# Dense products of a linear-attention and experts kernel: plain float32 on four 32-column tiles of the array, in place of three products of split halves

### What is the reference?

```python
# stage 1, for each batch and head
state = alpha[t][:, None] * state + outer(k[t], v[t])
y[t] = q[t] @ state
# stage 2: x is y as 3072 tokens x 384
xn = x / sqrt(mean(x * x) + 1e-6) * rms_g
g = xn @ w_gate                      # 384 x 1536
x = (g * sigmoid(g) * (xn @ w_val)) @ w_out      # 1536 x 384
# stage 3
e = argmax(x @ w_gate2)              # 8 experts
out = softmax_at_e * sigmoid(x @ w_output_gate)[e] * (relu(x @ w1[e]) @ w2[e])   # 384 x 1024 x 384
```

### What does the change do?

Each dense product becomes one plain float32 product, issued as four matmuls that each use 32 columns of the array (32 of the 128 outputs), and that differ in their weights and stream the same columns. The split halves, the instructions and semaphores that made them, and the landing buffers are gone: weights are loaded to where TensorE reads them, and one copy or product writes each activation. Narrow slots compute their hidden values in the wide slots' layout, so their transposes (L1348) go too. The stages of the attention are moved to other chunks of the step, with the last transpose of tokens now after the first `w_out` product.

```diff
-        def passes(w_hi, w_lo, x_hi, x_lo):
-            return (w_hi, x_hi), (w_hi, x_lo), (w_lo, x_hi)
+        def tiled_product(pe, to, rows, weights, moving, start, stop):
+            for tile in COLUMN_TILES:
+                mm = pe.matmul(to[tile, rows], weights(tile), moving, start=start, stop=stop)
+            return mm
...
             if i == 0:
-                at = ((2, 4, 6), (7, 9, 11))
+                at = ((2, 4, 6), (7, 10, AFTER))
...
             else:
-                at = ((1, 2, 3), (5, 6, 7), (9, 10, 11))
+                at = ((1, 3, 5), (5, 7, 9), (9, 11, AFTER))
...
                     if first and k % PIECE == 0:
-                        pe.wait_ge(piece_lo, 2 * (k // PIECE) + w + 1)
+                        pe.wait_ge(piece_in[2 * (k // PIECE) + w], 16)
                     for kc in range(KC):
-                        for n, (wp, xp) in enumerate(passes(wgv_hi, wgv_lo, xnt_hi, xnt_lo)):
-                            mm = pe.matmul(gv_bank(k)[w][:, cols], wp[:, w, k, kc, :], xp[:, h, kc, cols],
-                                           start=(kc == 0 and n == 0), stop=(kc == KC - 1 and n == 2))
+                        mm = tiled_product(pe, gv_bank(k)[w], cols, lambda tile: wgv[:, w, k, kc, tile], xnt[:, h, kc, cols],
+                                           start=(kc == 0), stop=(kc == KC - 1))
...
-                    if t == 0 and k in (0, FC - 2, FC - 1):
-                        pe.wait_ge(hid_ready, FC * i + max(k + 1, FC - 2))
-                    for n, (hp, wp) in enumerate(passes(hidden(hid_hi, i), hidden(hid_lo, i), wo_hi, wo_lo)):
-                        mm = pe.matmul(to[:, 0:WIDE], hp[:, k, P * t:P * t + P], wp[:, k, :],
-                                       start=(k == 0 and n == 0), stop=(k == FC - 1 and n == 2))
+                    if t == 0 and k == FC - 1:
+                        pe.wait_ge(h_ready, FC * i + FC)
+                    mm = tiled_product(pe, to, slice(0, WIDE),
+                                       lambda tile: hid[:, k, P * t + tile.start:P * t + tile.stop], wo_sb[:, k, :],
+                                       start=(k == 0), stop=(k == FC - 1))
...
             for t in range(SIZES[i]):
                 project(t)
+                if t == 0:
+                    for (b, c), _ in STAGES[i].get(AFTER, ()):
+                        pe_turn_x(pe, b, c)
...
-                pool.wait_ge(hid_hi_ready, FC * i + k + 1)
-                pool.tensor_tensor(hidden(hid_lo, i)[:, k, cols], h32[:, k % 2, cols], hidden(hid_hi, i)[:, k, cols].bitcast(F32),
-                                   ALU.subtract)\
-                    .then_inc(hid_ready, 1)
...
+                def hidden(s):
+                    n = P * tiles_of(s)
+                    pe.wait_ge(rt_copied, s + 1)
+                    pe.wait_ge(w1_in[s % RAW], 16 * (s // RAW + 1))
                     for f in range(EC):
...
+                        for k in range(KC):
+                            mm = tiled_product(pe, eh_b[f // 2], slice(at, at + n), lambda tile: w1_ring[:, s % RAW, f, k, tile],
+                                               rows_t[:, k, 0:n], start=(k == 0), stop=(k == KC - 1))
...
-                        for n, (hp, wp) in enumerate(passes(eh_hi, eh_lo, w2_hi[:, s % 2], w2_lo[:, s % RAW])):
-                            mm = pe.matmul(ey_b[o % 2][:, 0:DM], hp[:, s % 2, k, P * t:P * t + P], wp[:, k, :],
-                                           start=(k == 0 and n == 0), stop=(k == EC - 1 and n == 2))
+                        mm = tiled_product(pe, ey_b[o % 2], slice(0, DM),
+                                           lambda tile: eh[:, s % 2, k, P * t + tile.start:P * t + tile.stop],
+                                           w2_ring[:, s % RAW, k, :], start=(k == 0), stop=(k == EC - 1))
```

More of the change, by code:

```diff
@@ L245, in shared @@
             return made
[L248 to L259, removed]
+        FREE_ROWS = 3 * STEP_T * DM + 4 * STEP_N + WIDE
+        (wgv, _, zeros, turned_too, kept), (w1_ring, w2_ring) = shared(
+            [("wgv", [P, 2, FC, KC, P], F32), ("wgv_rest", [P, RAW * (EC * KC * P + EC * DM) - 2 * FC * KC * P - FREE_ROWS], F32),
+             ("zeros", [P, WIDE], F32), ("turned_too", [P, 3, STEP_T, DM], F32), ("kept", [P, 4, STEP_N], F32)],
+            [("w1_ring", [P, RAW, EC, KC, P], F32), ("w2_ring", [P, RAW, EC, DM], F32)])
+        xnt = sb("xnt", [P, 2, KC, STEP_N])
+        sig = sb("sig", [P, 2, STEP_N])
+        second_masked = sb("second_masked", [P, 2, PAIRS, P])
         attention, routing = shared(
@@ L277, in build @@
         (unit, vals, khat, qhat, whole, inv_whole, kt, masked, state, sprime, xn, rms_sb, wr_sb) = attention
-        (rows, is_row, rows_t_hi, rows_t_lo, tiles_in, tiles_cum, rank, first_col, pos, prow, nth, col, start, pos_i, row_i,
+        (rows, is_row, rows_t, tiles_in, tiles_cum, rank, first_col, pos, prow, nth, col, start, pos_i, row_i,
          full_i, full_pairs, full_cum, taken, taken_at, so_far, first_end, first_e) = routing
[L282 to L291, removed]
+        (wo_sb, hid), expert = shared(
+            [("wo_sb", [P, FC, WIDE], F32), ("hid", [P, FC, STEP_N], F32)],
+            [("eh", [P, 2, EC, SLOT], F32), ("ey", [P, EY_RING, DM], F32), ("in_col", [P, UNITS, COLS_LEFT], F32R),
              ("pairs_end", [P, SLOTS, EXPERTS], F32), ("singles_end", [P, SLOTS, EXPERTS], F32),
@@ L296, in build @@
             + [("singles_at", [P, 1], F32), ("spare", [P, 1], F32)])
-        wo_hi, wo_lo, hid_hi, hid_lo = projection
-        (w2_hi, eh_hi, eh_lo, hn, ey, in_col, pairs_end, singles_end, pair_e, single_e, tiles_i, tiles, pairs, single, left,
+        (eh, ey, in_col, pairs_end, singles_end, pair_e, single_e, tiles_i, tiles, pairs, single, left,
          pairs_cum, single_cum, pair_at, jump, moved, singles_at, spare) = expert
@@ L371, in build @@
         SCORES, VALUES, TURN = range(3)
+        AFTER = FC
         def stages(i):
             if i == 0:
-                at = ((2, 4, 6), (7, 9, 11))
+                at = ((2, 4, 6), (7, 10, AFTER))
             elif SIZES[i + 1] == 2:
-                at = ((1, 3, 5), (7, 9, 11))
+                at = ((1, 4, 7), (7, 10, AFTER))
             elif SIZES[i] == 2:
-                at = ((0, 1, 3), (4, 5, 7), (8, 9, 11))
+                at = ((0, 2, 4), (4, 6, 8), (8, 11, AFTER))
             else:
-                at = ((1, 2, 3), (5, 6, 7), (9, 10, 11))
-            return {k: (units_ahead(i)[n], stage) for n, ks in enumerate(at) for stage, k in enumerate(ks)}
+                at = ((1, 3, 5), (5, 7, 9), (9, 11, AFTER))
+            found = {}
+            for n, ks in enumerate(at):
+                for stage, k in enumerate(ks):
+                    found.setdefault(k, []).append((units_ahead(i)[n], stage))
+            return found
         STAGES = [stages(i) for i in range(STEPS - 1)] + [{}]
-        ROUTER_AT = {4: (0, 1), 5: (2, 3)}
+        ROUTER_AT = {5: (0, 1), 6: (2, 3)}
         FOLD_AT = 8
[L388 to L391, removed]
         def put_off(i, b, c):
@@ L632, in act_router_out @@
             act.wait_ge(router_in_place, 1)
[L633 to L640, removed]
+            act.activation(wo_sb[:, :, DM:], router_rows_b[:, 0:FC * 2 * EXPERTS].rearrange("p (f e) -> p f e", f=FC),
+                           ACT.Copy).then_inc(router_out, 1)
         def act_gates(act, i):
@@ L666, in act_step @@
                 act.activation(sig[:, k % 2, cols], gv_bank(k)[0][:, cols], ACT.Sigmoid).then_inc(sig_ready, 1)
-                if k:
-                    upper(k - 1)
                 if k == 1 and not first:
                     act_gates(act, i - 1)
-                if first and k == ROUTER_SPLIT_AT:
-                    act_router_hi(act)
-                if first and k in PIECE_AT:
-                    act_piece(act, PIECE_AT[k])
-                if k in STAGES[i]:
-                    (b, c), stage = STAGES[i][k]
+                for (b, c), stage in STAGES[i].get(k, ()):
                     if stage == SCORES:
@@ L687, in act_step @@
                     act_router_out(act)
-            upper(FC - 1)
-            if first:
-                for n in LAST_PIECES:
-                    act_piece(act, n)
             if i < STEPS - 1:
@@ L694, in act_step @@
                     act_y1(act, i, t)
+                    if t == 0:
+                        for (b, c), _ in STAGES[i].get(AFTER, ()):
+                            act_x(act, b, c)
         def two_pairs(of, s):
@@ L858, in dve_step @@
                 dve.wait_ge(gs_done, n)
-                if not (first and k < 2):
-                    dve.wait_ge(hid_ready, n - 2)
-                dve.tensor_tensor(h32[:, k % 2, cols], gv_bank(k)[1][:, cols], sig[:, k % 2, cols], ALU.mult)\
+                dve.tensor_tensor(hid[:, k, cols], gv_bank(k)[1][:, cols], sig[:, k % 2, cols], ALU.mult)\
                    .then_inc(h_ready, 1)
@@ L868, in dve_step @@
                     early_work[k]()
```

(222 more changed lines are left out.)

153 lines of the change are left out of this document (18 added, 135 removed).

### Where does the old version spend its time?

The page is one execution under the profiler, slowest core; times in us unless marked ns, Lnnn a source line. Parts: engine busy times, 40 slices in busy tenths (PEclk is TensorE's granted clock), DMA queues, the critical chain, the costliest instruction groups (busy, mean ns, idle before and its releaser), DMA issues.

```text
span 864.5 us, 21584 instructions
## 1 busy us (share of the span) xinstructions
PE 848.3 (98%) x9400; PEld 821.1 (95%) x9400; DVE 526.6 (61%) x1099; ACT 325.4 (38%) x569; POOL 276.7 (32%) x290
## 2 busy tenths in 40 slices
PE   6999999999999999999999999999999999999997
PEld 5889999999999999999999999999999999999997
DVE  6785829456347437518607507659777857767762
ACT  3453313223123213213303312255465746555732
POOL 2452424424315315404604402320242324233301
PEclk9999999999999999999999999999999999999999
DMA  6941212203103102202201000193576748666720
GB/s 236 367 141 46 67 47 75 85 11 102 48 10 108 51 1 84 84 1 76 74 20 39 2 1 29 34 418 142 193 280 261 306 189 313 245 264 241 311 88 23
DMA packets 24576, 110.53 MB, mean 128 GB/s; under 512 B 3528, under 2 KB 12380, under 8 KB 19618
## 3 DMA queue, kind: packets, MB, share of 16 engines
q1 hardware_dynamic: 20370, 98.12, 31.3%
q0 software_dynamic: 3968, 10.84, 3.3%
q10 hardware_dynamic: 144, 0.20, 0.1%
HBM read 99.69 MB, written 10.83 MB: 128 GB/s over the span
## 4 chain that ended last, share of the span: by engine, by line
PE 83%; DVE 1%; issue 0%; POOL 0%; ACT 0%; POOLq 0%
PE bank L539 29%; PE bank L579 15%; PE bank L1363 15%; PE bank L1320 12%; PE bank L1339 3%; PE bank L423 2%; PE bank L471 1%; PE bank L466 1%; PE bank L1300 1%; PE bank L431 1%; PE bank L452 1%; PE bank L1348 1%; PE bank L489 1%; PE bank L1286 0%; PE bank L1269 0%
## 5 line engine op out<-in xcount | busy, mean ns | idle before, releaser
L539 PE MATMUL bank<-xnt_hi,wgv_hi 128*128 128x384 f32 (+1 forms) x648 | 212.5, 328 | 0.6 <-DVE xnt_lo L774 0.3
L539 PE MATMUL bank<-xnt_hi,wgv_lo 128*128 128x384 f32 (+1 forms) x648 | 206.4, 319 | 0.0
L539 PE MATMUL bank<-xnt_lo,wgv_hi 128*128 128x384 f32 (+1 forms) x648 | 206.2, 318 | 0.0
L948 POOL TENSOR_TENSOR hid_lo<-h,hid_hi 128x384 fp32r<-128x384 f32 (+1 forms) x108 | 104.2, 969 | 284.0 <-ACT hid_hi L662 284.0
L855 DVE TENSOR_TENSOR sig<-bank,sig 128x384 f32<-128x384 f32 (+1 forms) x108 | 54.7, 506 | 168.5 <-ACT sig L666 166.3
L539 PEld LDWEIGHTS bank<-xnt_hi,wgv_hi 128*128 128x128 f32 x648 | 123.0, 190 | 4.2 <-issue 1.2
L539 PEld LDWEIGHTS bank<-xnt_lo,wgv_hi 128*128 128x128 f32 x648 | 123.3, 190 | 0.0
L539 PEld LDWEIGHTS bank<-xnt_hi,wgv_lo 128*128 128x128 f32 x648 | 123.1, 190 | 0.0
L1724 POOL DMA_INDIRECT out<-ey,row_token x31 | 41.8, 1348 | 206.9 <-DVE ey L1644 195.0
L666 ACT ACTIVATE sig<-bank 128x384 f32<-128x384 f32 (+1 forms) x108 | 49.2, 456 | 154.4 <-PE bank L539 154.4
L579 PE MATMUL bank<-wo_hi,hid_hi 128*128 128x400 f32 x288 | 99.8, 346 | 0.4 <-POOL hid_lo L948 0.3
(11 more groups left out here) (210 smaller groups left out, 1568.2 us busy)
## 6 DMA issues: line engine op xcount, KB each, us to landing
w_raw<-w SPq DMA_DIRECT2D x38, 1536.0 KB, 9.7
unit<-qka SPq DMA_DIRECT2D x22, 768.0 KB, 4.3
x_rows<-y SPq DMA_DIRECT2D x24, 192.5 KB, 2.7
vals<-v SPq DMA_DIRECT2D x24, 192.0 KB, 2.4
turned_too<-wo_turned SPq DMA_DIRECT2D x3, 576.0 KB, 10.6
landing<-wg SPq DMA_DIRECT2D x2, 768.0 KB, 10.8
landing<-wv SPq DMA_DIRECT2D x2, 768.0 KB, 11.8
land_d<-wo SPq DMA_DIRECT2D x2, 576.0 KB, 6.4
```

Of the source, the lines that this page charges most:

```text
L539: mm = pe.matmul(gv_bank(k)[w][:, cols], wp[:, w, k, kc, :], xp[:, h, kc, cols], start=(kc == 0 and n == 0), stop=(kc == KC - 1 and n == 2))
L948: pool.tensor_tensor(hidden(hid_lo, i)[:, k, cols], h32[:, k % 2, cols], hidden(hid_hi, i)[:, k, cols].bitcast(F32), ALU.subtract)\
```

### How fast was the old version?

| what | before |
|---|---|
| median of 3 runs (lowest, highest) | 868.52 us (866.85, 869.28) |
| time of the profiled execution | 866.32 us |
| its span in the profile | 864.5 us |
| granted TensorE clock, mean | 0.995 of full speed |
| PE busy | 848.3 us (98%) |
| PE weight loads busy | 821.1 us (95%) |
| DVE, ACT, POOL busy | 526.6, 325.4, 276.7 us |
| chain that ended last, on PE | 83% of the span |
| HBM traffic | 110.5 MB, mean 128 GB/s |

### What was expected?

TensorE was taken to bound the kernel everywhere; dense products adding about 170 us, less perhaps 4 us given back by relief, sooner start and fewer waits, led to a forecast of 1035 us, range 1014 to 1058 us.

### Did it help?

The edit cost 19.5% of the run time.

| | before | after |
|---|---|---|
| median (lowest, highest) | 868.43 us (866.85, 869.28) | 1037.18 us (1036.01, 1038.70) |
| ratio, 95% interval | | 1.1947 (1.1922 to 1.1972) |
| span of the profiled execution | 864.5 us | 1036.2 us |
| granted TensorE clock, mean | 0.995 | 0.994 |

What follows compares the result with a forecast made beforehand.

Steps and rivals of the forecast that it cites:

- The bound: Whole kernel: TensorE is busy 848.3 of 864.5 us, so relieving other engines buys at most the 16 us of idle time.
- The main cause: All dense products: at 384 columns, plain float32 on four tiles takes 0.65 us, against 0.52 us for three float32r products.
- The lengths that the prediction derived for the float32r products: Dense products before the change: three matmuls take about 0.36 us at 256 columns, 0.54 at 400 and 0.68 at 512.
- The tiles: Dense products after: four tiles run together, each at 1.7 ns a column, finishing a product in 0.65 us at 384 columns.
- changes between the full array and tiles: Whole kernel: such switches stay about as many, since the attention's transposes still use the full array; no time counted.
- The relief: Whole kernel: the relief of the splits, a sooner start and fewer waits give back perhaps 4 us.
- the products' terms: Gate and value 73 us more, `w_out` 40, expert `w2` 32, `w1` 23 wide, 8 narrow, less some 6 of transposes: about 170.

### Why was the prediction right?

The forecast was 1035 us; 1037.2 were measured.

**The bound.** It said that TensorE bounds the kernel everywhere, so that only the price of a dense product counts. This is right. TensorE's busy time grew by 166.4 us and the span by 171.7. With the products alone changed, and the splits and their waits kept, the kernel took 1039.1 us, 2 us from the full change.

**The main cause.** A dense product in plain float32 costs TensorE about 1.69 ns a column, and three float32r products cost 3 x 0.455 = 1.36 ns: 0.646 us against 0.52 at 384 columns, a quarter more, on work that filled 716 of 864 us. The sum by measured prices: 680 products of 384 columns x 0.127 us = 86; 288 of 400 x 0.125 = 36; 504 of 256 x 0.086 = 43; narrow slots 168 x 0.223 less 42 x 0.70 = 8; that is 173 us, less some 6 for the transposes that went, 167. The busy time says 166.4. The prices were to be had before the change: the routers' plain float32 products took 0.65 us at 384 columns and the attention's the same 1.7 ns a column, and the dense ones came out at 0.646. One float32 matmul costs as much as 3.7 float32r matmuls, so three float32r products are the cheaper way, and four, by estimate, would not be. The lengths that the prediction derived for the float32r products were near: 0.36, 0.54 and 0.68 us at 256, 400 and 512 columns, measured 0.35, 0.547 and 0.70; it took the first from the lengths of records, which differ by 0.048 us where the distances between starts differ by 0.056.

The Trainium skill, "FP8 and Floating Point Precision", TensorE Precision Notes, counts true float32 as four passes through the array (both halves of one operand times both halves of the other). An estimate from that count is that the change adds a fourth product to three, a third more. The traces agree in the direction and give a factor of 1.24 in place of 1.33, since a float32r matmul takes 0.455 ns a column and a quarter of a plain float32 one takes 0.42.

**The tiles.** It said that four tiles side by side finish a product in the time of one, each at its own pace. This is right: with only two of the four tiles in the experts' products a slot's 24 products still took 10.46 us, and with full-array float32 matmuls in their place 10.36 us. A product with 128 output rows needs all four tiles, and so there was nothing to gain. It also said that changes between the full array and tiles stay about as many, and put them at nothing. That is wrong: in stage 3 the kernel before had only full-array matmuls, and the kernel after leaves its tiles for every group of transposes, which costs some 0.15 us each time (0.48 against 0.33 us for three transposes). Without the tiles the kernel took 1023.4 us, so the tiles carry 14 of the 169 us, half of it at the start and half in small parts later, these changes among them.

**The relief.** It said that the missing splits, a sooner start and fewer waits give back some 4 us. This step failed: TensorE's idle time went from 16.2 to 21.5 us, mostly by a stall of 3.6 us at 45 to 49 us which no wait of the program explains and which was followed by half the clock for 6 us, and the whole rest of the change, which takes 506 us of work off three other engines, moved the time by 2 us. The error here is 9 us (5 more in place of 4 less). It did not show because the products' terms had been put at 170 us and came to 166, and because the measured time grew by 3 us less than the profiled span. So the price of the products was forecast rightly, and that the total came within 2 us is in part luck.

**What stayed open.** The cause of the 3.6 us stall was not tested. It stands at the same place in the kernel with two tiles in the experts (32,692 instructions), and not with full-array matmuls (18,324). The kernel with the products alone changed has 36,724 instructions and doesn't have it either, so their number alone doesn't explain it. The traces show one more difference: from 45 to 49 us the transfers keep the DMA engines full in the two kernels with the stall and in the full-array one (share above 1.0), while with the products alone changed the share is 0.44. A long stream of instructions together with full DMA engines would fit all four; no run separates the two. Of the small losses after stage 2, only the changes at the transposes were followed up.

### What carries over to other kernels?

Where one engine is busy 98% of the span, price the change on that engine alone, and take the price from a place where the kernel already runs the new form: two starts in the timeline, not the length of a record. Here, where every product has 128 rows, tiles of the array gained nothing; half of the tiles took as long as all four, so an unused tile is time lost, though no run here put other work on one. And before counting on a cheaper product, look at the engines that feed it: with a third of the products gone, the kernel before gained 126 us and not 239, because waits for VectorE and a lower clock took the rest.

### What did the runs show of the hardware?

- Four matmuls on tiles of 32 columns, one full-array matmul and even two tiles alone take the same time per column, 1.7 ns in plain float32 (0.436, 0.43 and 0.436 us at 256 columns).
- A busy share of 95% for weight loads did not make them the limit of the float32r products: each loads 128 columns of weights, and yet its price follows the columns streamed, 0.117, 0.173, 0.182 and 0.233 us at 256, 384, 400 and 512, 0.45 to 0.46 ns a column at each. In plain float32 the share was 51% on tiles and 68% on the full array, with the same price of a product.
- Idle stretches of TensorE came with a lower clock. A stall of 3.6 us was followed by 6 us at half the clock (0.50), in which three products of 256 columns took 2.55 us in place of 1.3. With the third product left out, the busy share fell from 98% to 88% and the mean granted clock from 0.995 to 0.948, which is worth 35 us on top of the 76 us more of idle time.
- A group of transposes on the full array between products on tiles took 0.14 to 0.15 us longer than between full-array products (0.48 against 0.33 us for three, 0.80 against 0.66 for six).
